# Preparing queries and keys in six units a pair of heads, with the rounding on GpSimd, and the weighted values in five pieces

### What does this kernel compute?

```python
q_bits = (np.einsum('bhsd,dk->bhsk', q, proj) > 0).astype(np.int64)
k_bits = (np.einsum('bhsd,dk->bhsk', k, proj) > 0).astype(np.int64)
q_bucket = np.sum(q_bits * powers, axis=-1)
k_bucket = np.sum(k_bits * powers, axis=-1)
mask = q_bucket[:, :, :, None] == k_bucket[:, :, None, :]
scores = scale * np.matmul(q, k.transpose(0, 1, 3, 2))
scores = np.where(mask, scores, -1000000000.0)
scores = scores - np.max(scores, axis=-1, keepdims=True)
attn = np.exp(scores)
attn = attn / (np.sum(attn, axis=-1, keepdims=True) + 1e-09)
out = np.matmul(attn, v)
...
x = _moe_ref(x=x, **moe_kwargs)
return _moe2_ref(x=x, **moe2_kwargs)
```

### What was edited?

A later pair (the first is prepared as before) has six units: two transposes of q, its hash, two transposes of k, its hash. ScalarE copies the transposed halves as fp32 into a new tile, `turned`. The hash is two plain fp32 matmuls with 64 columns of weights, one for each half of the positions. VectorE writes the hash rows of each head and half with one compare, 12 rows instead of 64; the rows below them are zeroed once. GpSimd rounds each half to its high part and subtracts to get the low part. The sync engine makes four moves a side instead of six: two pieces that lie side by side in the stacks go in one. The units stand in steps 0, 1, 2, 4, 5 and 6 of the twelve. The weighted values come in five pieces, in steps 1 to 5 of a head, the last of two chunks. GpSimd splits the first four weight chunks one by one, between the pairs.

```diff
@@ -26,8 +26,13 @@
     PAIRS = HEADS // 2
     STEPS = HEADS * NT
     UNITS = 8
+    LATER_UNITS = 6
+    UNIT_STEPS = {0: 0, 1: 1, 2: 2, 4: 3, 5: 4, 6: 5}
+    FIRST_STEPS = {1: 0, 2: 1, 3: 2, 4: 3, 5: 4, 6: 5}
+    PLANES = {2: (0, 1), 3: (2, 3), 6: (4,), 7: (5, 6), 8: (7,)}
+    FIRST_PLANES = {3: (0, 1, 2, 3), 6: (4,), 7: (5, 6), 8: (7,)}
     PS = 2 * NT
-    CHUNKS = NT // 2
+    PIECES = ((0,), (1,), (2,), (3,), (4, 5))
     HALF = S // 2
     SCALE = 1.0 / float(D) ** 0.5
 
@@ -114,8 +119,8 @@
             v_raw = tmp(c, "v_raw", [P, 2, 2, NT * D])
             prob = tmp(c, "prob", [P, 2, S])
             oT_head = tmp(c, "oT", [P, 2, HALF])
-            q_hi = tmp(c, "q_hi", [P, S], F32R)
-            q_lo = tmp(c, "q_lo", [P, S], F32R)
+            q_parts = tmp(c, "q_parts", [P, 2, S], F32R)
+            q_hi, q_lo = q_parts[:, 0], q_parts[:, 1]
             k_hi = tmp(c, "k_hi", [P, S], F32R)
             k_lo = tmp(c, "k_lo", [P, S], F32R)
             proj_sb = tmp(c, "proj_sb", [P, bits])
@@ -125,6 +130,9 @@
             hash_m = tmp(c, "hash_m", [P, 2, 2, P], F32R)
             thr = tmp(c, "thr", [P, 4])
             thrQ, thrK, sclQ, sclK = (thr[:, i:i + 1] for i in range(4))
+            turned = tmp(c, "turned", [P, S])
+            hash_w = tmp(c, "hash_w", [P, 2, D])
+            thr_w = tmp(c, "thr_w", [P, 4])
             neg_max = tmp(c, "neg_max", [P, 2, 2])
             exp_arg = tmp(c, "exp_arg", [P, 2, 2])
             row_sum = tmp(c, "row_sum", [P, 2, NT])
@@ -220,6 +228,15 @@
                 at = 2 * BLOCK + n * S if n < 6 else 2 * BLOCK + (n + 2 * NT) * S
             return W[:, at:at + S]
 
+        def stacks(slot, which):
+
+            if slot < 2:
+                at = BLOCK // 2 + slot * BLOCK + which * S
+            else:
+                n = (slot - 2) * 4 + which
+                at = 2 * BLOCK + n * S if n < 6 else 2 * BLOCK + (n + 2 * NT) * S
+            return W[:, at:at + 2 * S]
+
         QA, QB, KA, KB = range(4)
 
         def oT(hd):
@@ -229,13 +246,21 @@
         def av_bank(hd):
             return psM if hd == HEADS - 1 else psV
 
-        def unit_bank(u, first):
-
-            return (psS[:, 0, 0], psS[:, 0, 1], psS[:, 1, 0], psS[:, 1, 1], psT[:, 0], psT[:, 1], psV, psM)[u] if first else psM
+        def unit_bank(u):
+
+            return (psS[:, 0, 0], psS[:, 0, 1], psS[:, 1, 0], psS[:, 1, 1], psT[:, 0], psT[:, 1], psV, psM)[u]
+
+        def units_done(pr, u):
+
+            return (UNITS + LATER_UNITS * (pr - 1) if pr else 0) + u
+
+        def drained(pr, u):
+
+            return (UNITS + 8 * (pr - 1) if pr else 0) + u
 
         def moved(pr):
 
-            return max(96 * pr - 48, 0)
+            return max(64 * pr - 32, 0)
 
         def columns(t, buf, j):
 
...
@@ -410,17 +438,15 @@
 
         @block.sync
         def _(sp):
-            def load_qk(pr):
-                src = 2 * pr
-                for raw, view, s, u in ((q_raw, q_v, s_q, 2), (k_raw, k_v, s_k, 4)):
-                    if pr:
-                        sp.wait_ge(s_unit, UNITS * (pr - 1) + u)
-                    for hh in range(2):
-                        sp.dma_start(raw[:, :, hh], view[src + hh].rearrange("p (t d) -> p t d", d=D)).then_inc(s, 16)
+            def load_raw(pr, side):
+                raw, view, s = ((q_raw, q_v, s_q), (k_raw, k_v, s_k))[side]
+                sp.wait_ge(s_unit, units_done(pr - 1, (2, 4 if pr == 1 else 5)[side]))
+                for hh in range(2):
+                    sp.dma_start(raw[:, :, hh], view[2 * pr + hh].rearrange("p (t d) -> p t d", d=D)).then_inc(s, 16)
 
             def load_v(pr):
                 if pr >= 2:
-                    sp.wait_ge(s_AV, 2 * CHUNKS * (pr - 1))
+                    sp.wait_ge(s_AV, 2 * len(PIECES) * (pr - 1))
                 sp.dma_start(v_raw[:, pr % 2], v_v[2 * pr:2 * pr + 2].rearrange("h p n -> p h n")).then_inc(s_v[pr % 2], 16)
 
             def stage_chunk(block, c):
@@ -453,17 +479,28 @@
             sp.dma_start(q_raw[:, :, 0], q_v[0].rearrange("p (t d) -> p t d", d=D)).then_inc(s_q, 16)
             sp.dma_start(proj_sb[0:D, :], proj).then_inc(s_proj, 16)
             sp.dma_start(k_raw[:, :, 0], k_v[0].rearrange("p (t d) -> p t d", d=D)).then_inc(s_k, 16)
-            load_qk(1)
+            load_raw(1, 0)
+            load_raw(1, 1)
             for pr in range(PAIRS):
                 if pr >= 2:
                     sp.wait_ge(s_S, PS * (pr - 1))
                 for hi, lo, s, u in ((q_hi, q_lo, s_stq, 2), (k_hi, k_lo, s_stk, 4)):
-                    sp.wait_ge(s_ud, UNITS * pr + u)
+                    if pr:
+                        sp.wait_ge(s_qklo, 4 * (pr - 1) + u)
+                    else:
+                        sp.wait_ge(s_ud, u)
                     for hh in range(0 if pr else 1, 2):
                         rows, slot = slice(hh * D, (hh + 1) * D), 2 * (pr % 2) + hh
-                        moves = (((QA, 0, hi), (QA, 1, hi), (QB, 0, lo)), ((KA, 0, hi), (KA, 1, lo), (KB, 0, hi)))[u // 2 - 1]
-                        for which, at, src in moves:
-                            sp.dma_start(stack(slot, which)[at * D:(at + 1) * D].bitcast(F32), src[rows].bitcast(F32)).then_inc(s, 16)
+                        if u == 2:
+                            upper, lower, which = q_parts[rows].bitcast(F32), hi[rows].bitcast(F32), QA
+                        else:
+                            upper, lower, which = hi[rows, None, :].bitcast(F32).to_broadcast([D, 2, S]), lo[rows].bitcast(F32), KA
+                        sp.dma_start(stacks(slot, which)[0:D].bitcast(F32).rearrange("p (a n) -> p a n", a=2), upper).then_inc(s, 16)
+                        sp.dma_start(stack(slot, which)[D:P].bitcast(F32), lower).then_inc(s, 16)
+                    if pr and u == 2:
+                        if pr + 1 < PAIRS:
+                            load_raw(pr + 1, 0)
+                        load_v(pr)
                 if pr == 0:
                     load_v(0)
                     sp.dma_start(w_router[:, :, 0:E], w_gate.rearrange("(c p) e -> p c e", p=P)).then_inc(s_wr, 16)
...
@@ -544,8 +579,49 @@
             for which, at in ((QA, 0), (QA, 1)):
                 nc.gpsimd.tensor_scalar(stack(0, which)[at * D:(at + 1) * D], q_hi[0:D], 1.0, None, ALU.mult).then_inc(s_first, 1)
             pool.wait_ge(s_first, 6)
-            for c in range(4):
-                split_chunk(0, c)
+            for slot in (2, 3):
+                for which in (QB, KB):
+                    nc.gpsimd.memset(stack(slot, which)[D:P].bitcast(F32), 0.0).then_inc(s_wide, 1)
+            pool.wait_ge(s_wide, 4)
+            nc.gpsimd.memset(hash_w[:], 0.0).then_inc(s_wide, 1)
+            nc.gpsimd.memset(thr_w[:, 0:2], 0.0).then_inc(s_wide, 1)
+            nc.gpsimd.memset(thr_w[:, 2:3], -MASK).then_inc(s_wide, 1)
+            nc.gpsimd.memset(thr_w[:, 3:4], 1.0).then_inc(s_wide, 1)
+            pool.wait_ge(s_proj, 32)
+            pool.wait_ge(s_sign, 4)
+            for n in range(4):
+                pool.wait_ge(s_wide, 8 + 2 * n)
+                rows = slice(32 * n, 32 * (n + 1))
+                for side, base, step in ((0, bits - 1, -1), (1, -bits, 1)):
+                    nc.gpsimd.affine_select(out=thr_w[rows, side:side + 1], in_=thr_w[rows, side:side + 1], compare_op=ALU.is_ge,
+                                            fill=-FLT_MIN, base=base, pattern=[[0, 1]], channel_multiplier=step).then_inc(s_wide, 1)
+            for hh in range(2):
+                pool.wait_ge(s_wide, 16 + 2 * hh)
+                rows = slice(hh * D, (hh + 1) * D)
+                for side in range(2):
+                    nc.gpsimd.tensor_tensor(hash_w[rows, side, hh * 32:hh * 32 + 2 * bits].rearrange("p (n b) -> p n b", n=2),
+                                            proj_sb[rows, None, :].to_broadcast([D, 2, bits]),
+                                            sign[rows, side, :, None].to_broadcast([D, 2, bits]), ALU.mult).then_inc(s_wide, 1)
+
+            pool.wait_ge(s_wide, 20)
+
+            def round_half(pr, i):
+
+                c = slice(i % 2 * HALF, (i % 2 + 1) * HALF)
+                hi, lo = ((q_hi, q_lo), (k_hi, k_lo))[i // 2]
+                n = 4 * (pr - 1) + i + 1
+                pool.wait_ge(s_hi, 4 * pr + i + 1)
+                if i in (0, 2):
+                    pool.wait_ge((s_stq, s_stk)[i // 2], moved(pr))
+                nc.gpsimd.tensor_tensor(hi[:, c], turned[:, c], ones_col[:].to_broadcast([P, HALF]), ALU.mult).then_inc(s_qkhi, 1)
+                pool.wait_ge(s_qkhi, n)
+                nc.gpsimd.tensor_tensor(lo[:, c], turned[:, c], hi[:, c].bitcast(F32), ALU.subtract).then_inc(s_qklo, 1)
+
+            for pr in range(1, PAIRS):
+                for i in range(4):
+                    round_half(pr, i)
+                if pr <= 4:
+                    split_chunk(0, pr - 1)
             pool.wait_ge(s_S, PS * (PAIRS - 1))
             for c in range(4, 8):
                 split_chunk(0, c)
```

(120 more changed lines are left out.)

### What does the profiler show before the change?

One profiled execution on the slowest core, in us unless ns is written; L12 is line 12 of the kernel. 1 busy time (PEld: TensorE's weight loads), 2 busy tenths in 40 slices (PEclk: granted clock), 3 DMA queues, 4 the chain that ended last, 5 costly groups with the idle time before them and its releaser, 6 DMA issues.

```text
span 929.8 us, 13504 instructions
## 1 busy us (share of the span) xinstructions
PE 889.1 (96%) x4998; PEld 775.9 (83%) x4998; DVE 394.9 (42%) x751; ACT 414.2 (45%) x698; POOL 307.9 (33%) x208
## 2 busy tenths in 40 slices
PE   7999999999998699999999999999999999999997
PEld 5667666666656689999999999999889899999996
DVE  6876776676855722222222222222333333333222
ACT  5767667667665034344343444422453323333222
POOL 3201100000610145685655656579753200100100
PEclk9999999999999799999999999999999999999999
DMA  6772473364303123757656544353532110000000
GB/s 162 176 175 62 116 176 83 94 153 103 101 31 114 37 83 113 249 166 223 193 183 201 173 155 162 117 175 113 185 124 68 45 34 23 34 0 1 35 0 35
DMA packets 69269, 103.98 MB, mean 112 GB/s; under 512 B 33268, under 2 KB 35316, under 8 KB 69204
## 3 DMA queue, kind: packets, MB, share of 16 engines
q1 hardware_dynamic: 54112, 72.75, 27.2%
q0 software_dynamic: 5488, 15.51, 5.3%
q10 hardware_dynamic: 9604, 14.88, 4.7%
HBM read 64.61 MB, written 20.81 MB: 92 GB/s over the span
## 4 chain that ended last, share of the span: by engine, by line
PE 86%; DVE 8%; issue 2%; ACT 2%; DMA 1%; POOL 1%; SPq 0%; ACTq 0%; DVEq 0%; POOLq 0%
PE psS L889 15%; PE psS L1041 15%; PE psS L1056 10%; PE psS L907 7%; PE psV L764 7%; PE psT L750 5%; PE psS L737 5%; PE psV L1056 5%; PE psV L907 4%; PE psM L907 4%; DVE W L1112 3%; PE psM L721 2%; PE psT L922 1%; ACT probT L1461 1%; PE psT L868 1%
## 5 line engine op out<-in xcount | busy, mean ns | idle before, releaser
L539 POOL TENSOR_TENSOR W<-staged,W 128x1024 fp32r<-128x1024 f32 x80 | 191.5, 2395 | 127.0 <-ACT W L1528 108.3
L889 PE MATMUL psS<-xT_hi,W 128*128 128x416 f32 x512 | 142.4, 359 | 1.1 <-DVE xT_lo L1315 1.1
L1041 PE MATMUL psS<-x2T_hi,W 128*128 (+1 forms) x512 | 132.6, 340 | 0.0
L1452 ACT ACTIVATE prob<-psS,exp_arg 128x768 f32<-128x768 f32 x96 | 95.4, 994 | 27.6 <-DVE exp_arg L1121 27.3
L1118 DVE TENSOR_REDUCE neg_max<-psS 128x1 f32<-128x768 f32 x96 | 91.5, 953 | 36.3 <-PE psS L737 35.5
L1321 DVE SCALAR_TENSOR_TENSOR hT_lo<-psS,hT_hi 128x416 fp32r<-128x416 f32 x64 | 37.9, 592 | 156.4 <-ACT hT_hi L1521 156.4
L1461 ACT ACTIVATE probT<-psT 128x768 f32<-128x768 f32 x96 | 77.9, 812 | 56.0 <-PE psT L750 54.4
L1041 PEld LDWEIGHTS psS<-x2T_hi,W 128*128 128x128 f32 x512 | 93.1, 188 | 5.2 <-POOL W L539 0.4
L534 POOL TENSOR_TENSOR W<-staged,ones_col 128x1024 fp32r<-128x1024 f32 x13 | 24.6, 1894 | 214.5 <-PE psS L737 132.5
L737 PE MATMUL psS<-W 128*128 128x384 f32 x384 | 91.2, 360 | 4.2 <-ACT prob L1452 3.4
L889 PEld LDWEIGHTS psS<-xT_hi,W 128*128 128x128 f32 x512 | 92.9, 189 | 2.3 <-issue 1.2
(11 more groups left out here) (258 smaller groups left out, 1406.5 us busy)
## 6 DMA issues: line engine op xcount, KB each, us to landing
staged<-in_moe_w SPq DMA_DIRECT2D x64, 512.0 KB, 3.6
ys_dram<-x_sb ACTq DMA_DIRECT2D x68, 208.0 KB
W<-q_hi SPq DMA_DIRECT2D x30, 192.0 KB, 3.4
W<-k_hi SPq DMA_DIRECT2D x30, 192.0 KB, 3.7
staged<-in_moe_w_in SPq DMA_DIRECT2D x8, 512.0 KB, 3.5
staged<-in_moe_w_out SPq DMA_DIRECT2D x8, 512.0 KB, 3.6
v_raw<-in_v SPq DMA_DIRECT2D x8, 384.0 KB, 4.5
x_dram<-x_sb SPq DMA_DIRECT2D x2, 1536.0 KB, 7.0
```

Source lines behind the costliest of these rows:

```text
L539: nc.gpsimd.tensor_tensor(W[:, at + BLOCK:at + BLOCK + CH], staged[:, n % 2], W[:, at:at + CH].bitcast(F32), ALU.subtract).then_inc(s_spli ...
L889: mm = nc.tensor.matmul(psS[:, 0, f % 2, 0:TM], W[:, at:at + P], x[:, t % 2, c], start=c == 0 and n == 0, stop=c == DC - 1 and n == 2)
L1041: mm = nc.tensor.matmul(psS[:, 0, f % 2, 0:GN], W[:, at:at + P], x[:, bass.ds(buf + c * GN, GN)], start=c == 0 and n == 0, stop=c == DC - ...
L1452: nc.scalar.activation(prob[:, o, :].rearrange("p (a c) -> p a c", a=2), psS[:, o, :, 0:HALF], ACT.Exp, bias=exp_arg[:, o, 0:1], scale=exp ...
```

### How fast was the old version?

| | before |
|---|---|
| time, median of three runs | 931.55 us |
| profiled execution, time and span | 931.59 us, 929.8 us |
| TensorE, share of the span busy | 96% |
| 140 to 195 us (attention): busy TensorE, VectorE, ScalarE, GpSimd | 52.48, 36.77, 39.28, 0.00 us |
| granted TensorE clock, 0 to 305 us | 1.00 |
| ScalarE copy of the transposed probabilities (probT) | 812 ns |
| ScalarE read of the row sum | 203 ns |
| ScalarE copy of a unit (q_hi, k_hi) | 498, 495 ns |
| GpSimd multiply by one, 128x1024 | 1893 ns |
| GpSimd subtraction, 128x1024 | 2385 ns |
| copy of a part into the stacks, issue to landing | 3.4 us (q), 3.7 us (k) |

### Faster or slower?

The edit saved 1.7% of the run time.

The kernel with the change took 915.34 us, the median of four runs (913.15 to 916.43); the kernel before took 931.15 us beside it (930.41 to 932.51). The ratio is 0.9826, with a 95% interval of 0.9804 to 0.9847. The profiled execution took 916.43 us, the slowest of the four, with a span of 914.6 us.

A forecast was written before the change was run, and what follows sets the result against it. The prediction took TensorE to bound the kernel in the attention stage. About 7 us less hash-unit work and 8 us less waiting sum to 15 us, giving 916 us, 909 to 925 in 8 of 10 cases.

The forecast's parts named there:

- The sum: Attention stage: 7 us less hash-unit work plus 8 us less waiting make 15 us, all on TensorE's path.
- That TensorE bounds the attention: Attention stage: TensorE sets the kernel's pace there, at 33.8 us for a pair of heads before the change.
- The hash work saved by the units, sized at 7 us: Later pairs: four hash units become two of about 0.72 us, saving about 1.0 us a pair, 7 us over seven.
- That cut work would come out in full: Attention stage: all of the 15 us lies on TensorE's path and so shortens the kernel's end.
- The waits, sized at 8 us: TensorE's waits, 7.2 us for VectorE's planes and 5.0 us for transposed-probability copies: 8 of these 12 us come back.
- the free step: Later pairs: the new units leave a step free before psM is used again, one reason for the 8 us.
- VectorE being relieved of its subtractions: Later pairs: VectorE loses four subtractions a pair, another reason for the 8 us less waiting.
- That smaller pieces of the weighted values bring waits back: Weighted values: smaller pieces spread them over the steps, a further reason for the 8 us; no separate size given.
- That GpSimd's rounding and the moves of k would fit in three steps: Later pairs: GpSimd gets some 6 us of rounding; k's copies start near step 7, three steps before the scores.
- The forecast's slower kernel: k's rounding and moves land late, TensorE stands about 4 us in each of seven pairs: 943 us; slower: 0.08.
- That ScalarE would keep part of the gain: Attention steps: ScalarE's 2.0 us, 2.5 with a unit copy, is close under TensorE's shorter steps and keeps some gain.
- That the stages behind are unchanged: Stages after the attention: claimed to stay as they were, with no gain or loss there.

### Why was the prediction right?

The forecast was a gain of 15 us, made of 7 us less matmul work and 8 us less waiting for TensorE. Measured were 915.34 us against 931.15 us, 15.8 us less.

**The main cause is the six-unit preparation: it has less hash work for TensorE, and it is placed so that TensorE no longer stands for VectorE's compares.** With the units of the change and the weighted values left in three pieces, the kernel took 915.78 us, so the units alone give the whole gain, within what the intervals can tell. In that kernel the attention ended 14.8 us earlier than before, of which TensorE's busy time gave 8.7 us (260.5 to 251.8) and its idle time 6.1 us (22.6 to 16.5). Its wait for the compares was a single one of 1.4 us, against 8.0 us in fourteen before. The units' parts, among them the fewer moves and the smaller compares, were not all tried by themselves.

**The sum: right, partly by luck.** The forecast put 7 us on less work and 8 us on less waiting. In the kernel with the change TensorE's busy time fell by 3.1 us and its idle time by 10.2 us. The smaller pieces of the weighted values, which the forecast gave no price, and a slower clock at the first pair took back most of the saved work; more waiting went than was forecast. The two errors nearly cancelled.

**That TensorE bounds the attention: right.** With the change it was idle for 12.3 of the attention's 269.8 us. Multiplying the hash twice, 9.0 us more of its work, made the kernel 7.1 us slower. In a pair of the middle the 1.3 us of two doubled units came out in full, 32.6 us against 31.2; the difference arose at the first pair, where the doubled kernel stood 1.0 us and not 2.5 us and kept its full clock.

**The hash work saved by the units, sized at 7 us: a little low.** With three pieces, as before, TensorE's busy time fell by 8.7 us. The estimate took 0.6 us for an old unit of three fp32r products and 0.72 us for a new one. In the chain that ended last both took 0.80 us: the new one stands alone too and pays its fill, and an old one that TensorE had to wait for cost its full time. How the 8.7 us divide between matmuls and fills was not measured apart.

**That cut work would come out in full: right only together with the removed wait.** Taking a third of each hash unit's products out of the kernel before cut TensorE's busy time by 3.8 us and ended the attention just 2.4 us earlier, because the wait for the compares grew from 8.0 to 9.6 us. A hash unit followed the one before by a step, and all used one PSUM bank, so a unit that ended sooner only stood earlier for VectorE.

**The waits, sized at 8 us: near, and the free step was the right reason.** The free step is one with no unit in it, between q's hash and k's first transpose. With the units kept and this step taken away, the kernel took 924.64 us, 9.3 us more at the same work (TensorE's busy time was 257.2 against 257.5 us). VectorE being relieved of its subtractions, the other reason given, was not one: with the rounding back on VectorE the kernel took 915.26 us.

**That smaller pieces of the weighted values bring waits back: right about the waits, wrong about the gain.** Five pieces in place of three lowered the wait for the copies of the transposed probabilities from 3.6 to 0.4 us, but each piece of one chunk costs 0.80 us where half of a two-chunk piece costs 0.72 us. In the kernel before, the pieces alone took 5.1 us of idle time away and added 3.4 us of busy time, and gave 2.5 us of time. On top of the new units they gave 0.4 us, less than the intervals can tell from nothing, and a middle pair took 31.2 us with and without them. The prediction left out their price.

**That GpSimd's rounding and the moves of k would fit in three steps: only just.** In a middle pair k's low part landed at 168.4 us and the scores that need it began at 168.6 us, after 0.37 us of idle time. At another pair it was late by 0.2 us and at the first by 2.5 us. The forecast's slower kernel had this wait at about 4 us in each of seven pairs; it came in three of them, 3.1 us in all.

**That ScalarE would keep part of the gain: not seen.** Between 85 and 250 us TensorE's matmuls had no wait for ScalarE at all with the change.

**That the stages behind are unchanged: as far as the runs tell.** The stretch from the end of the attention to the end of the span was 646.7 us before and 644.8 us after, and 644.3 to 646.7 us in the six other kernels, so the last 1.9 us of the difference between the two profiled executions are within what this stretch varies by.

The lost time at the first pair was more than its wait. TensorE, idle for 2.53 us, found a slower clock when it went on. The timeline of the kernel with the change:

```profile
34.74 0.96 PE L831 MATMUL psS<-W 128*128 128x384 f32 x4
...
37.09 0.97 PE L831 MATMUL psS<-W 128*128 128x384 f32 x4
...
38.65 0.87 PE L858 MATMUL psV<-probT,v_raw 128*64 128x384 f32 x4
42.04 1.16 PE L831 MATMUL psS<-W 128*128 128x384 f32 x4 [2.53 <-DMA W<-k_lo]
43.00 1.48 PE L844 MATMUL psT<-ident,prob 128*128 128x128 f32 x6
44.41 1.55 PE L858 MATMUL psV<-probT,v_raw 128*64 128x384 f32 x4
45.89 0.99 PE L831 MATMUL psS<-W 128*128 128x384 f32 x4
```

The six transposes took 1.48 us instead of 0.82 us and the piece 1.55 us instead of 0.87 us; the mean granted clock from 40 to 45 us was 0.76, between the full 2.4 GHz and the halved 1.2 GHz. From the scores at 42.04 us to those at 45.89 us is 3.85 us; the same three groups took 2.35 us from 34.74 to 37.09 us, so the slower clock cost 1.5 us. The kernel without the free step waited 2.7 us at this place and had 0.79 from 40 to 45 us. The kernel with the rounding on VectorE stood 2.1 us for the compares, until 27.94 us, and had 0.74 from 30 to 35 us. The kernel with three pieces waited 1.8 us for k's low part and kept a granted clock of 1.00. The Trainium skill, page "TensorE: Matmul & The Clock Gate", section "HAM oscillation — how this bites in real kernels", describes a kernel whose waits for data leave the engine throttled when it resumes; this trace agrees, with the numbers above.

### What carries over to other kernels?

Before cutting work on the bounding engine, ask what it waits for right behind that work: in one PSUM bank that passes from unit to unit, a shorter unit turns into a longer wait unless the reader gets time as well, and an empty step in the right place was worth 9.3 us here at no cost in work. Cutting a block of matmuls into smaller pieces smooths the steps but each piece pays its fill, so price the pieces before counting on the waits they remove. Work moved to an idle engine gains nothing when nobody waited for it where it was, and it can lengthen a path, here the moves of k, that had room before.

### What did the runs show of the hardware?

A small instruction of VectorE, the one that makes the bias of the exponentials from 128x2 elements, took 0.16 us as a rule and up to 1.88 us with the change. Before the change it had taken up to 1.81 us, when GpSimd split weights. With the change those of 0.5 us and more between 85 and 250 us ended within 0.03 us of an instruction of GpSimd. VectorE's timeline in the kernel with the change:

```profile
145.44 0.96 DVE L1221 TENSOR_REDUCE neg_max<-psS 128x1 f32<-128x768 f32 x1
146.44 0.85 DVE L1224 SCALAR_TENSOR_TENSOR exp_arg<-neg_max 128x2 f32<-128x2 f32 x1
```

and GpSimd's in the same kernel:

```profile
146.26 1.00 POOL L618 TENSOR_TENSOR q_parts<-turned,q_parts 128x384 fp32r<-128x384 f32 x1
```

GpSimd's subtraction ran until 147.26 us and the small instruction until 147.29 us. Of 63 such instructions between 85 and 250 us the mean was 342 ns; it was 253 ns before the change, and 264 ns with the rounding on VectorE. The reductions from PSUM beside them stayed at 0.96 us. The Trainium skill, page "SBUF — State Buffer", section "SBUF: two separate sides", says that VectorE and GpSimd share a pair of ports under an exclusive lock, which a VectorE instruction with two SBUF inputs needs while GpSimd reads SBUF; this instruction reads the same tile twice from SBUF, and the trace agrees. It cost no time here, as TensorE did not wait for ScalarE in that stretch, but where the statistics are critical it could.

VectorE's compares write 12 rows each with the change and 64 before, and take the same time for it: between 85 and 250 us, 40 of them took 675 ns each on average with the change, and 40 took 678 ns before.
